# Windowed attention and two gated layers: the down pairs of two supers turned to move tokens, with a store through the sync queue

### What is the reference?

```python
def _attn_ref(q, k, v):                      # 4 batches, 8 heads, 576 positions, 64 columns
    scores = np.matmul(q, k.transpose(0, 1, 3, 2)) / np.sqrt(D)
    scores = np.where((rel >= 0) & (rel < 64), scores, -1e9)
    ...
    return np.matmul(attn, v)

def reference(...):
    x = attn_out.transpose(0, 2, 1, 3).reshape(2304, 512)
    x = (sigmoid(x @ w_gate) * (x @ w_val)) @ w_out          # 512 -> 1536 -> 512
    return ((x @ w_a) * (x @ w_b)) @ w_out2                  # 512 -> 1536 -> 512
```

### Which lines change?

Down pairs of the first two supers now hold weights still and move tokens in 384 columns, as up pairs do; the last super stays as it was. Their accumulator `acc_t` has output columns in the partitions. At the end of each of these supers VectorE transposes it in blocks of 32 x 32, in four instructions of 128 x 768, and the sync queue stores it in 16 transfers. Each of them writes 768 pieces of 32 columns (128 bytes), 12,288 pieces for a super. They stand behind the load of the second weights of the new super's second pair (and, at the first turn of supers, behind the load of `xr`, the next tokens), and ahead of the first weights of its third pair, a down pair. The kernel before has transfers in pieces of 128 bytes too, in the other direction: `q_blocks` and `k_blocks`, 576 pieces in each.

```diff
+        def tokens_move(g):
+            return kind_of(g)[0] == "up" or g // PAIRS2 < SUPERS - 1
...
-        def acc_of(i, j, u):
+        def acc_of(g, i, j, u):
+            if tokens_move(g):
+                return acc_t[:, 2 * i + u, j * BW:(j + 1) * BW]
...
-            for s in range(SUPERS - 1):
-                for made in (c11, c22, c12, c21):
-                    for u in range(2):
-                        pool.wait_ge(made[u], PAIRS2 * (s + 1))
-                pool.dma_start(out[s * SUPER:(s + 1) * SUPER, :].rearrange("(i p) n -> p i n", p=P),
-                               acc[:, :, :]).then_inc(out_stored, 16)
-            pool.wait_ge(out_stored, 16 * (SUPERS - 1))
+        def store_out(eng, s):
+            for t in range(KT):
+                eng.wait_ge(out_turned, KT * s + t + 1)
+                for a in range(0, P, BLOCK):
+                    eng.dma_start(
+                        out[s * SUPER:(s + 1) * SUPER, t * P + a:t * P + a + BLOCK].rearrange("(n c) d -> c n d", c=BLOCK),
+                        acc_t[a:a + BLOCK, t, :].rearrange("c (n d) -> c n d", d=BLOCK)).then_inc(out_stored, 16)
...
                 load_wc(n)
                 if n == 2 * PAIRS2 + 3:
                     load_xr(2)
+                if n % (2 * PAIRS2) == 3 and n > 3:
+                    store_out(sp, n // (2 * PAIRS2) - 1)
...
-                if kind_of(g)[0] == "up":
+                if tokens_move(g):
                     x_at = (K * (g // PAIRS2) + k) % XC_SLOTS
                     for t in range(2):
                         w_h, w_l = (wc[:, slot, u, i, at + t * P:at + (t + 1) * P] for i in range(2))
-                        m_h, m_l = (xc[:, x_at, i, t * BW:(t + 1) * BW] for i in range(2))
+                        if kind_of(g)[0] == "up":
+                            m_h, m_l = (xc[:, x_at, i, t * BW:(t + 1) * BW] for i in range(2))
+                        else:
+                            m_h, m_l = hc_hi[:, t, k, :], hc_lo[:, t, k, :]
                         mm = three(full(b), w_h, w_l, m_h, m_l, opens and t == 0, t == 1)
...
-                        act.wait_ge(out_stored, 16 * (g // PAIRS2))
-                    to = acc_of(0, 0, u)
+                        act.wait_ge(out_stored, OUT_IN * (g // PAIRS2))
+                    to = acc_of(g, 0, 0, u)
...
                 if more and q == 8:
                     x_lo_of(s + 1, 6)
+                    for made in (c11, c22, c12, c21):
+                        for u in range(2):
+                            dve.wait_ge(made[u], g + 1)
+                    for t in range(KT):
+                        dve.transpose(acc_t[:, t, :], acc_t[:, t, :]).then_inc(out_turned, 1)
```

More of the change, by code:

```diff
@@ L70 @@
 UNIT_TILES = (range(0, 2), range(2, TILES))
+OUT_IN = 4 * KT * 16
 XC_SLOTS, WC_SLOTS = 13, 3
@@ L181, in attention_mlp_program @@
         acc = place("acc", A_ACC, [P, 2 * TILES, DM])
+        acc_t = place("acc_t", A_ACC, [P, KT, SUPER])
         tt = place("tt", A_TT, [P, 7, BW])
@@ L224, in attention_mlp_program @@
         hc_hi_ready, hc_lo_ready = sem("hc_hi_ready"), sem("hc_lo_ready")
-        out_stored, last_stored = sem("out_stored"), sem("last_stored")
+        out_turned, out_stored, last_stored = sem("out_turned"), sem("out_stored"), sem("last_stored")
         mlp1 = (moe_w_gate, moe_w_val, moe_w_out)
@@ L650, in _ @@
             store_last(sp, 1, 0, 2)
+            sp.wait_ge(out_stored, OUT_IN * (SUPERS - 1))
             sp.wait_ge(last_stored, 5 * 16)
@@ L1106, in snapshot5 @@
                 act.wait_ge(free22, held(g))
-                act.copy(acc_of(1, 1, u) if opening(g) else t22(g, u), b5(g, u)).then_inc(snap5[u], 1)
+                act.copy(acc_of(g, 1, 1, u) if opening(g) else t22(g, u), b5(g, u)).then_inc(snap5[u], 1)
             def snapshot2(g, u):
@@ L1112, in snapshot2 @@
                 act.wait_ge(free12, held(g))
-                act.copy(acc_of(0, 1, u) if opening(g) else t12(g, u), ch(g, u)).then_inc(snap2[u], 1)
+                act.copy(acc_of(g, 0, 1, u) if opening(g) else t12(g, u), ch(g, u)).then_inc(snap2[u], 1)
             def copy21(g, u):
@@ L1118, in copy21 @@
                 if opening(g):
-                    act.copy(acc_of(1, 0, u), ch(g, u)).then_inc(c21[u], 1)
+                    act.copy(acc_of(g, 1, 0, u), ch(g, u)).then_inc(c21[u], 1)
                 else:
@@ L1472, in first_down @@
                 for u in range(2):
-                    add11(g, u, acc_of(0, 0, u))
+                    add11(g, u, acc_of(g, 0, 0, u))
                 for u in range(2):
-                    add22(g, u, acc_of(1, 1, u))
+                    add22(g, u, acc_of(g, 1, 1, u))
                 for u in range(2):
-                    add12(g, u, acc_of(0, 1, u))
+                    add12(g, u, acc_of(g, 0, 1, u))
             def later_down(g):
@@ L1484, in add_snapshot @@
                         dve.wait_ge(ready[u], g - 2)
-                    a = acc_of(i, j, u)
+                    a = acc_of(g, i, j, u)
                     d = dve.tensor_tensor(a, a, taken(g, u), ALU.add)
@@ L1507, in later_down @@
                     dve.wait_ge(c21[u], g - 2)
-                    a = acc_of(1, 0, u)
+                    a = acc_of(g, 1, 0, u)
                     dve.tensor_tensor(a, ch(g, u), a, ALU.add).then_inc(c21[u], 1)
```

### Where does the old version spend its time?

The page is one execution under the profiler, slowest core; times in us unless marked ns, Lnnn a source line. Parts: engine busy times, 40 slices in busy tenths (PEclk is TensorE's granted clock), DMA queues, the critical chain, the costliest instruction groups (busy, mean ns, idle before and its releaser), DMA issues.

```text
span 926.5 us, 16870 instructions
## 1 busy us (share of the span) xinstructions
PE 920.1 (99%) x6197; PEld 852.9 (92%) x6197; DVE 630.5 (68%) x1314; ACT 462.9 (50%) x914; POOL 187.0 (20%) x270
## 2 busy tenths in 40 slices
PE   8999999999999999999999999999999999999998
PEld 6999988888888888888999999999999999999998
DVE  7698787576676667556667375757676758564757
ACT  7787667665676567434344244515253334334232
POOL 4344343333323225246322000000000000000000
DMA  9999689875998739736853586766887676866663
GB/s 207 253 255 354 177 230 289 226 221 189 263 251 267 215 108 268 266 138 215 316 206 103 207 333 245 261 239 250 302 312 248 245 263 244 325 245 250 229 249 136
DMA packets 175073, 222.36 MB, mean 240 GB/s; under 512 B 108688, under 2 KB 129680, under 8 KB 172688
## 3 DMA queue, kind: packets, MB, share of 16 engines
q1 hardware_dynamic: 158048, 170.42, 57.0%
q0 software_dynamic: 15200, 50.34, 16.7%
q10 hardware_dynamic: 1744, 0.52, 0.3%
HBM read 178.78 MB, written 42.47 MB: 239 GB/s over the span
## 4 chain that ended last, share of the span: by engine, by line
PE 98%; DVE 1%; DMA 0%; issue 0%; ACTq 0%; DVEq 0%
PE ps L748 17%; PE ps L750 16%; PE ps L749 16%; PE ps L889 14%; PE ps L887 14%; PE ps L888 14%; PE ps L740 2%; PE ps L703 2%; PE ps L716 2%; DMA k_nat<-in_k 0%; DVE probs_b L1227 0%; DVE q_t L1265 0%; PE ps L677 0%; PE ps L678 0%; DVE row_inv L1254 0%
## 5 line engine op out<-in xcount | busy, mean ns | idle before, releaser
L748 PE MATMUL ps<-x_hi,gv_hi 128*128 128x512 f32 (+2 forms) x488 | 178.7, 366 | 0.8 <-DVE neg_max L1227 0.8
L750 PE MATMUL ps<-x_hi,gv_lo 128*128 128x512 f32 (+2 forms) x488 | 178.0, 365 | 0.0
L749 PE MATMUL ps<-x_lo,gv_hi 128*128 128x512 f32 (+2 forms) x488 | 177.9, 365 | 0.0
L887 PE MATMUL ps<-xc,wc 128*128 128x384 f32 x504 | 170.2, 338 | 0.0
L888 PE MATMUL ps<-xc,wc 128*128 128x384 f32 x504 | 170.2, 338 | 0.0
L889 PE MATMUL ps<-xc,wc 128*128 128x384 f32 x504 | 170.2, 338 | 0.0
L1413 DVE TENSOR_TENSOR tt<-ps,tt 128x384 f32<-128x384 f32 x108 | 59.1, 556 | 83.5 <-PE ps L889 83.1
L889 PE MATMUL ps<-wc,hc_lo 128*128 128x256 f32 x378 | 106.9, 283 | 0.0
L887 PE MATMUL ps<-wc,hc_hi 128*128 128x256 f32 x378 | 106.9, 283 | 0.0
L888 PE MATMUL ps<-wc,hc_hi 128*128 128x256 f32 x378 | 106.9, 283 | 0.0
L251 POOL DMA_DIRECT2D w_raw<-in_moe_w_gate x60 | 45.7, 762 | 300.7 <-DVE wo_lo L1304 295.0
(11 more groups left out here) (116 smaller groups left out, 1673.0 us busy)
## 6 DMA issues: line engine op xcount, KB each, us to landing
wc<-wprep SPq DMA_DIRECT2D x54, 1024.0 KB, 6.9
wc<-wprep SPq DMA_DIRECT2D x54, 768.0 KB, 5.7
wprep<-p_out SPq DMA_DIRECT2D x18, 1792.0 KB, 7.0
w_raw<-in_moe_w_gate POOLq DMA_DIRECT2D x60, 256.0 KB, 4.1
w_raw<-in_moe_w_val POOLq DMA_DIRECT2D x60, 256.0 KB, 5.0
w_raw<-in_moe_w_out POOLq DMA_DIRECT2D x60, 256.0 KB, 5.2
v_nat<-in_v SPq DMA_DIRECT2D x40, 128.0 KB, 6.3
xr<-x_dram SPq DMA_DIRECT2D x3, 1536.0 KB, 10.2
```

The lines of the kernel that those rows point to most:

```text
L748: pe.matmul(dst, w_h, m_h, start=first, stop=False)
L749: pe.matmul(dst, w_h, m_l, start=False, stop=False)
L750: return pe.matmul(dst, w_l, m_h, start=False, stop=last)
L887: pe.matmul(dst, s_h, m_h, start=opens, stop=False, skip_group_check=True)
```

### How fast was the old version?

| | before |
|---|---|
| median time of three runs | 929.03 us |
| the profiled execution's own time / its span | 928.4 / 926.5 us |
| TensorE matmul busy, instructions | 920.1 us (99%), 6197 |
| VectorE busy | 630.5 us (68%) |
| ScalarE busy | 462.9 us (50%) |
| GpSimd busy | 187.0 us (20%) |
| granted TensorE clock | 1.0 of full speed |
| moved by DMA | 222.36 MB, mean 240 GB/s |
| chain that ended last | TensorE 98%, VectorE 1% |

### What did the forecast say?

The prediction took TensorE to bound the kernel, its matmuls busy 99% of the span. Stalls of +6 us less 1.9 us from the down pairs gave about 933 us, range 926.6 to 946, with 0.56 for slower by over 0.2%.

### Did it help?

Run time went up by 1.1%.

The change makes the kernel slower: 938.74 us (938.24 to 940.06, four runs) against 928.77 us for the kernel before on the same chip (927.94 to 929.91, four runs), a ratio of 1.011 with a 95% interval of 1.0095 to 1.0125. The profiled execution spans 937.2 us, where the one before spanned 926.5: 10.7 us more.

A forecast was written before the change was run, and what follows sets the result against it.

The forecast's parts named there:

- the two waits: TensorE at the third pair after each turn of supers: stalls for weights behind the store pieces, +6 us together.
- The first wait: First turn of supers, third pair: weights land near 689 us, wanted at 685.07, a stall of some 4 to 5 us.
- The pieces' own time: Store in the sync queue: 12,288 pieces take about 13 us, from reads of 4,608 pieces in 4.88 us.
- the feared case: Store writes in pieces take half as long again as reads: both stalls grow 6 to 7 us, time passes 945.
- The second wait: Second turn of supers, third pair: no xr load stands in the queue, so the stall is about 1 us.
- The gain of the down pairs: Second layer on TensorE: six down pairs take the up pair's form, 6 x 0.32 = 1.9 us off the path.
- VectorE was judged rightly: Start of a super: four transposes, about 0.9 us each, fit into the 6.10 us in which VectorE waits.
- strongest way to "not slower": Sync queue overlaps stores and loads, weights land before their pair, nothing stalls: 927.1 us; faster by over 0.2% had 0.25.

### Why was the prediction wrong in size?

**The main cause.** The sync queue issued in order, and 12,288 pieces of 128 bytes stood ahead of the weight load of the new super's third pair. The 16 transfers held the queue for 17.26 us at the first turn of supers and 14.62 us at the second; the load went out 17.8 us after the `xr` load instead of 5.3, and TensorE waited for it: the pair began 6.53 and 3.51 us after it could have. With the same pieces issued from GpSimd's queue the kernel took 926.94 us instead of 938.74, with the store at the same place in the sync queue but in 2 KB rows 925.32, and the kernel before with nothing changed but its store, made into such pieces there, 940.2 instead of 928.25. Whether 128-byte packets would delay the weights from another queue too stays open, since GpSimd's queue carried the pieces in 1,536 packets, not 24,576.

The prediction named this mechanism and the direction, and held 933 us for likeliest. The step that failed is the sizing of the terms: it added 6 us for the two waits and took off 1.9 for the quicker down pairs, and the traces show +10.0 of waits, +4.4 of slow clock, -3.2 of gain and -0.5 of an earlier start.

**The first wait was too small, because the queue was slower on both sides of the pieces.** The prediction let the `xr` load, issued at 665.21 us, and the weights before it end near 672, the pieces near 683 and the third pair's weights near 689, where the pair wanted them at 685.07: a wait of 4 to 5 us. In the kernel after, the super and its `xr` load came 2.2 us sooner (663.03), and the pair again wanted its weights 19.9 us after that load's issue. It got them after 26.4 us, not 23.8. The pieces began to move 8.5 us after the issue (forecast 6.8) and ended after 18.9, near the forecast 17.8; from the last piece to the start of the pair it took 7.5 us (682.0 to 689.45), where 6 were counted and 2 MB at 400 GB/s are 5.2. Just behind the pieces the rate was still 172 GB/s (682 to 684 us); why, no run shows.

**That the weights came at 689.4, where the prediction had them, is luck.** The earlier super hid the longer queue. And the forecast's sum does not close: 13 us of pieces from 672 on give 685, not 683, and 5.2 us of weights then 690.

**The pieces' own time was put too high.** The 13 us were scaled from reads in 128-byte pieces, at a DMA share of 0.75. The writes took 10.5 and 11.0 us, 157 GB/s at a share of 0.91 and 0.89. So the feared case, writes that take half as long again as the reads, did not come. The Trainium skill (DMA: Bandwidth & Descriptors, Specifications) asks for at least 512 bytes for full rate; the trace agrees, 162 GB/s for pieces against 405 for weights at like DMA shares.

**The second wait was forecast at about 1 us and measured 3.5.** That it would be shorter without an `xr` load was right: the pieces began 14.5 us after the start of the super instead of 18.1, and the wait was 3.0 us shorter than the first. But it has the first one's error in it: 11.0 us of pieces, then 7.6 us to the start of the pair (820.51 to 828.13).

**The clock was left out.** The forecast's sum has no term for it. During the first wait the granted clock fell from 1.00 to 0.50 (1.2 GHz), and was back only after some 6 us of matmuls. The third pair took 17.35 us instead of 14.57, and at the second turn 16.71 instead of 15.10: 4.4 us that no wait shows, because TensorE counts as busy in them. The Trainium skill (TensorE: Matmul & The Clock Gate, Part 1) names half and full as the two states of this clock; the stretches agree, 0.50 and 1.00, with mixed values only where a stretch holds a switch. Waits of 1.31 us (pieces from GpSimd's queue) and 1.97 us (the old down form with the pieces) were followed by no fall.

**The gain of the down pairs was put too small.** The forecast took the up pair's 14.79 us for the new down pair; it takes 14.57, 0.54 less than the 15.11 of the old form. With the store as before, and the down form and the transposes kept, the kernel took 925.16 us, 3.1 less than the kernel before. Why a down pair is quicker than an up pair of the same matmuls no run here shows.

**VectorE was judged rightly.** Four transposes of 0.93 us each were to fall into its idle time at the start of a super; the 925.16 us above have them in them and lose nothing to them.

**The other side.** The prediction's strongest way to "not slower", that weights and stores overlap so that nothing stalls, did not come about in one queue; with the pieces in GpSimd's queue it nearly does, with 926.94 us and one wait of 1.31 us.

### What carries over to other kernels?

Before a store goes into a queue that also feeds TensorE, add up what stands ahead of the next load in that queue, in pieces and not in bytes: here 1.5 MB was harmless in 2 KB rows (925.32 us) and cost 10 us and more in 128-byte pieces (938.74 us), while the same pieces from GpSimd's queue, which carried them in far fewer packets, cost under 2 us against the rows. Count the whole way of a load from an event that both kernels have, and close the sum: here the third pair wanted its weights 19.9 us after the `xr` load was issued, 23.8 were forecast, and 26.4 were measured. And add to a wait of TensorE the slow clock behind it: here 10.0 us of waits brought 4.4 us more.

### What did the hardware show?

Each transfer of 768 pieces held the sync engine 0.57 us (median of 32), and 3.96 us at most. While the pieces moved from the sync queue, in packets of 128 bytes, the DMA engines were 93% busy at 149 GB/s (672 to 683 us). In the same 11 us, with the pieces from GpSimd's queue and weights from the sync queue, 374 GB/s moved. But the form differs too: GpSimd's queue carried the pieces in packets of some 2 KB on average, 1,536 for both supers, where the sync queue needed a packet for each piece. How much comes from the packets, and how much from the second queue, was not separated.
